# Chunked attention and two dense layers on one core: the scores of the third and fourth pairs of heads move behind the transposes and values of the first and second

## The diff under test

Only TensorE's order in the prelude differs. The third pair's scores come behind the first pair's values, the fourth pair's scores behind the second pair's values, and the warming matmuls are regrouped: 12, 3, 6, 3, 6 where there were 8, 6, 3, 5, 3, 8. No wait is changed in the functions themselves.

```diff
             pe.wait_ge(ident_ready, 1)
-            keep_clock(8)
-            score(2, 2, early=True)
-            keep_clock(6)
+            keep_clock(12)
             turn(0, 0, early=True)
             keep_clock(3)
             values(0, 0, early=True)
-            score(3, 3, early=True)
-            keep_clock(5)
+            score(2, 2, early=True)
+            keep_clock(6)
             turn(1, 1, early=True)
             keep_clock(3)
             values(1, 1, early=True)
-            keep_clock(8)
+            score(3, 3, early=True)
+            keep_clock(6)
             up(0, 0, True, [0])
             up(0, 1, True, [0])
             turn(2, 2, early=True)
```

## What the kernel has to compute

```python
# attention: q, k, v (4, 8, 768, 64), mem_k, mem_v (4, 8, 8, 64); chunk, left, right = 32, 16, 8
for c in range(nc):
    q_c = q[:, :, c_start:c_end]
    k_full = np.concatenate([mem_k, k[:, :, l_start:r_end]], axis=2)
    v_full = np.concatenate([mem_v, v[:, :, l_start:r_end]], axis=2)
    scores = scale * np.matmul(q_c, k_full.transpose(0, 1, 3, 2))
    scores = scores - np.max(scores, axis=-1, keepdims=True)
    a = np.exp(scores)
    a = a / (np.sum(a, axis=-1, keepdims=True) + 1e-09)
    out[:, :, c_start:c_end] = np.matmul(a, v_full)
x = out as (3072, 512)
h = x @ w_in                                  # (512, 2048)
x = (np.maximum(h, 0.0) + alpha * np.minimum(h, 0.0)) @ w_out
h = x @ moe2_w_in
return (h * (1.0 / (1.0 + np.exp(-1.702 * h)))) @ moe2_w_out
```

## Baseline

| what | value |
|---|---|
| time, median of three | 1090.99 us |
| profiled execution: its time, its span | 1091.02 us, 1089.1 us |
| mean granted clock of TensorE | 0.997 |
| PE busy over the span | 1077.1 us (99%) |
| DVE, ACT, POOL busy | 697.1, 404.4, 411.9 us |
| third pair's scores on TensorE | from 10.88 us, after 2.09 us idle for the load of that pair; next work at 11.53 |
| first transposes, first values | from 13.49, from 15.31 us |
| fourth pair's scores on TensorE | from 16.83 us; next work at 17.49 |
| second transposes, second values | from 18.47, from 20.15 us |

### One profiled run, no edit

One profiled execution on the slowest core, in us unless ns is written; L12 is line 12 of the kernel. 1 busy time (PEld: TensorE's weight loads), 2 busy tenths in 40 slices (PEclk: granted clock), 3 DMA queues, 4 the chain that ended last, 5 costly groups with the idle time before them and its releaser, 6 DMA issues.

```text
span 1089.1 us, 21005 instructions
## 1 busy us (share of the span) xinstructions
PE 1077.1 (99%) x8303; PEld 975.4 (90%) x8303; DVE 697.1 (64%) x1006; ACT 404.4 (37%) x674; POOL 411.9 (38%) x320
## 2 busy tenths in 40 slices
PE   8999999999999999999999999999999999999997
PEld 7999999999999999999999988888888888888886
DVE  6665565545646546545536264778887698797778
ACT  4443333333324333333333144344354245344330
POOL 4661332343343333313335223355343373324234
PEclk9999999999999999999999999999999999999999
DMA  8541444535435426323242076666777666676445
GB/s 312 186 177 38 155 157 174 177 106 193 157 117 198 152 92 222 129 95 135 82 175 88 18 263 194 194 194 194 267 223 242 194 192 193 194 250 214 169 138 172
DMA packets 80213, 185.82 MB, mean 171 GB/s; under 512 B 5376, under 2 KB 9472, under 8 KB 80128
## 3 DMA queue, kind: packets, MB, share of 16 engines
q1 hardware_dynamic: 62976, 146.83, 40.9%
q10 hardware_dynamic: 17152, 37.75, 9.4%
HBM read 142.61 MB, written 41.94 MB: 169 GB/s over the span
## 4 chain that ended last, share of the span: by engine, by line
PE 94%; DVE 2%; issue 1%; DMA 1%; ACT 1%; POOL 0%; POOLq 0%; SPq 0%; DVEq 0%; ACTq 0%
PE p_y L1159 8%; PE p_h L1141 8%; PE p_y L1160 8%; PE p_y L1161 8%; PE p_h L1142 8%; PE p_h L1143 8%; PE p_y L1171 6%; PE p_y L1170 6%; PE p_y L1169 6%; PE p_h L1171 4%; PE p_h L1169 3%; PE p_h L1170 3%; PE p_score L1121 2%; PE p_score L1171 2%; PE p_turn L1171 2%; PE p_score L1170 2%
## 5 line engine op out<-in xcount | busy, mean ns | idle before, releaser
L525 POOL TENSOR_TENSOR gs_lo<-hidden,gs_hi 128x1024 fp32r<-128x1024 f32 x60 | 154.4, 2576 | 273.9 <-ACT gs_hi L725 273.9
L455 POOL TENSOR_TENSOR g_lo<-g_raw,g_hi 128x384 fp32r<-128x384 f32 x112 | 120.9, 1079 | 307.6 <-ACT g_hi L600 307.6
L847 DVE TENSOR_SCALAR g_raw<-p_h,alpha_sb 128x384 f32<-128x384 f32 x124 | 76.3, 615 | 211.5 <-PE p_h L1143 209.5
L1159 PE MATMUL p_y<-g_hi,w_hi 128*128 128x384 f32 x512 | 175.9, 344 | 0.0
L1160 PE MATMUL p_y<-g_lo,w_hi 128*128 128x384 f32 x512 | 171.5, 335 | 0.0
L1161 PE MATMUL p_y<-g_hi,w_lo 128*128 128x384 f32 x512 | 171.4, 335 | 0.0
L1141 PE MATMUL p_h<-x_hi,w_hi 128*128 128x384 f32 x496 | 169.7, 342 | 0.0
L1143 PE MATMUL p_h<-x_hi,w_lo 128*128 128x384 f32 x496 | 165.8, 334 | 0.0
L1142 PE MATMUL p_h<-x_lo,w_hi 128*128 128x384 f32 x496 | 165.8, 334 | 0.0
L600 ACT ACTIVATE g_hi<-g_raw 128x384 fp32r<-128x384 f32 x128 | 67.3, 526 | 261.1 <-DVE g_raw L849 261.0
L1169 PE MATMUL p_y<-gs_hi,down_ring 128*128 128x512 f32 x336 | 130.9, 390 | 1.0 <-DVE rest L958 1.0
(11 more groups left out here) (148 smaller groups left out, 2002.1 us busy)
## 6 DMA issues: line engine op xcount, KB each, us to landing
up_ring<-pairs SPq DMA_DIRECT2D x84, 512.0 KB, 4.2
down_ring<-pairs SPq DMA_DIRECT2D x84, 512.0 KB, 4.3
pair_raw<-pair_qkv SPq DMA_DIRECT2D x28, 960.0 KB, 5.5
pairs<-pair_split ACTq DMA_DIRECT2D x16, 1024.0 KB, 5.0
pairs<-pair_split ACTq DMA_DIRECT2D x16, 768.0 KB, 3.6
w_ring<-weights SPq DMA_DIRECT2D x16, 512.0 KB, 3.4
w_raw<-halves ACTq DMA_DIRECT2D x16, 512.0 KB, 6.7
x<-y_out SPq DMA_DIRECT2D x32, 192.0 KB, 3.0
```

The source lines that it names most:

```text
L455: pool.tensor_tensor(g_lo[:, f % GRING, :], g_raw[:, f % 2, :], g_hi[:, f % GRING, :], ALU.subtract).then_inc(g_lo_done, 1)
L525: pool.tensor_tensor(gs_lo[:, j], source, gs_hi[:, j], ALU.subtract).then_inc(gs_lo_pool, 1)
L847: dve.tensor_scalar(g, h, 0.0, alpha_sb[:, f:f + 1], ALU.min, ALU.mult).then_inc(part_done, 1)
L1159: pe.matmul(o, w_hi[:, f, cols], g_hi[:, s, :], start=(f == 0), stop=False)
```

## Timing with the edit

The kernel now needs 0.56% more time.

The changed kernel takes 1097.72 us (median of four runs, 1095.67 to 1098.27), the kernel before in the same comparison 1090.71 us (1090.25 to 1091.44). The medians lie 7.0 us apart. The ratio, estimated from all the runs, is 1.0056 with a 95% interval of 1.0042 to 1.0069, which is a loss of 4.6 to 7.5 us. The profiled execution took 1097.54 us, with a span of 1095.7 us.

The account below looks back on a forecast made before the run. TensorE, gapless from 45 us, was the bound; before that, a chain alternating VectorE's softmax with short TensorE and ScalarE pieces. The sum was 1091.0 + 4.8 = 1095.8 us, range 1093.7 to 1098.3.

Parts of the forecast that it names:

- The late work of TensorE takes the delay whole: From 45 us on TensorE is busy without a gap (25.00 of 25.00 us), so a prelude delay reaches the end almost whole.
- The first pair gains nothing: Prelude: earlier first transposes are copied out only behind the second weight block's split; first values stay at 15.31 to 16.9.
- The third pair's mask 3.1 us later: Prelude, VectorE: third pair's scores follow the first values, taking about 0.6 us; mask at 17.6 instead of 14.44.
- 7.3 us from the third pair's mask to the end of the second values: Prelude: old stretch 14.44 to 21.74 carried over, so second values end near 24.9 and the fourth mask starts at 25.5.
- 3.6 us from the fourth pair's mask to the third pair's probabilities: Prelude: old stretch 19.40 to 23.02 carried over, giving third transposes at 29.1 instead of 24.21.
- the waits at 4.8 us: Third transposes 4.9 us later, or 4.8 with the small slack ahead of the copies; added whole to the kernel time.
- The clock "up to a microsecond or two": New TensorE idle, near 3 us before the second transposes, could lower its granted clock and add up to that much.
- Three warming matmuls fewer return nothing: Prelude, TensorE: the three matmuls dropped fall into idle time, so no time is gained.

## Review

### Why the prediction was right, with two terms mis-sized

The prediction was 0.4% slower, 1095.8 us, in a range of 1093.7 to 1098.3. Measured were 1097.72 us, 7.0 us above the kernel before by the medians; the ratio of the runs is 1.0056. The direction and the range held. The sum put nearly all of the loss on waits and treated the clock as an extra; the measured split is close to half and half. That the total came within 2 us is in part luck, as two errors in it cancelled.

**Main cause.** The scores of the third and fourth pairs start only behind the values of the first and second. So VectorE gets its next mask late. And TensorE, with no scores to do between, stands idle before the first transposes (1.69 us) and before the first values (2.62 us), and then its clock drops to 1.2 GHz while it does the very pieces that the chain waits for. With the changed order and the pauses filled with matmuls on zeros, the kernel took 1094.2 us against 1091.17 us for the kernel before: 3.0 us are the waits. The 3.5 us from there to 1097.72 are the clock. In the changed kernel the granted clock was 0.50 from 15.3 to 23.2 us and the two values took 2.63 and 2.77 us; with the pauses filled it was 1.00 and they took 1.59 us each.

**The late work of TensorE takes the delay whole: right.** It was argued from a stretch that is busy without a gap. VectorE's first operation on the dense layer's result shifted by 6.48 us (34.85 to 41.33) and the profiled span by 6.6 us (1089.1 to 1095.7). The stretch from the third transposes to that operation stayed as it was, 10.64 us before and 10.74 after, as the prediction had it.

**The first pair gains nothing: nearly right.** Its transposes did start earlier, at 11.13 instead of 13.49 us. But ScalarE copies them out only behind a weight split that waited 3.44 us for its load, and the first values began at 14.83 instead of 15.31 us, 0.48 us earlier, as that load came 0.48 us earlier too. Most of what came 2.36 us early went into an idle time of 2.62 us on TensorE.

**The third pair's mask 3.1 us later: right for the wait, short by the clock.** It was 3.96 us later in the changed kernel and 2.81 us later (17.25 for 14.44) with the pauses filled.

**7.3 us from the third pair's mask to the end of the second values, and 3.6 us from the fourth pair's mask to the third pair's probabilities: the step that failed.** Both were carried over from the old trace, with what happened to run beside them there. With the pauses filled and the clock at 1.00 the first took 17.25 to 23.46, 6.2 us, for two reasons. VectorE's two large operations took 0.56 us each where they had taken 0.95 and 0.77, which is 0.6 us. And the copy-out of the second transposes no longer waited behind a weight split on ScalarE: in the kernel before the transposes ended at 18.96 and the copy began at 19.45, with the pauses filled 21.14 and 21.17, which is almost 0.5 us. Before, then with the pauses filled:

```profile
18.39 1.04 ACT L557 ACTIVATE w_hi<-w_ring 128x1024 fp32r<-128x1024 f32 x1
19.45 0.38 ACT L568 ACTIVATE pt<-p_h 128x256 f32<-128x256 f32 x1
```

```profile
19.51 1.04 ACT L557 ACTIVATE w_hi<-w_ring 128x1024 fp32r<-128x1024 f32 x1
21.17 0.38 ACT L568 ACTIVATE pt<-p_h 128x256 f32<-128x256 f32 x1 [0.61 <-PE p_h L1105]
```

From the fourth pair's mask to the third transposes it was 3.34 us. With these stretches the prediction put the waits at 4.8 us; they cost 3.0, and the third transposes came 3.28 us later (27.49 for 24.21).

**The clock "up to a microsecond or two": too small.** It cost 3.5 us, and the sum had it at nothing. The idle time was seen as a risk only before the second transposes (about 3 us). In fact TensorE was already idle in the changed kernel for 1.69 us before the first transposes and 2.62 us before the first values, and worked 2.20 us in the 6.50 us up to 15.3; from there it ran at half clock. The sum should have walked the chain twice, at either clock. The two errors had opposite signs (waits 1.8 us too high, clock 3.5 us too low), which is why the total came within 2 us.

The split has one open end. The kernel before had a low clock of its own, 0.74 from 8.8 to 15.3 us. In the profiled execution with only the fourth pair's scores moved, which runs the same program up to the first values, the clock was 1.00 there and the third pair's mask came 0.83 us earlier. Against a kernel before at full clock the waits could therefore cost up to about 0.8 us more than 3.0, an estimate from these two masks.

**Three warming matmuls fewer return nothing: right.** With 30 of them in the old order the kernel took 1090.43 us against 1091.17 us, a ratio of 0.9996 with an interval of 0.9986 to 1.0006.

The two moves were also tried one at a time. The fourth pair's scores alone moved: 1092.47 us, 1.3 above the kernel before. The third pair's alone: 1094.24 us, 3.1 above it, with first values of 2.77 us. What the third pair's move would cost at full clock was not measured.

The changed kernel's runs spread with the clock: 1095.67, 1097.54, 1097.89 and 1098.27 us at a mean granted clock of 0.996, 0.993, 0.992 and 0.989. With the pauses filled, eight runs lay within 0.55 us.

### What to carry to other kernels

Where two engines alternate on a chain, let the feeding engine make the other one's next input before it turns to its own follow-up work. Here a score block of 0.6 us was placed behind 1.6 us of values, which themselves wait on a copy, and that starved the softmax on VectorE. Work that is started early but must wait for another engine's queue gains nothing and only moves the pause. And price a pause on TensorE twice, as idle time and as the pace of the short pieces after it; a run with the pauses filled by matmuls on zeros tells the two apart.

### What the runs showed of the hardware that was not expected

**The clock falls at pauses of under 3 us each.** In the changed kernel idle times of 1.69 and 2.62 us, with 1.1 us of transposes and warming matmuls between them (11.13 to 12.21), were followed by a granted clock of 0.50. That such sparse work is followed by the lower level agrees with the Trainium skill, page "TensorE: Matmul & The Clock Gate", Part 1: "the default state is throttled, and activity releases the throttle." The kernel with filled pauses, at 1.00 throughout, bears out the second half of the sentence. The small attention matmuls lose as much as the larger ones: 48 of them went from 1.59 to 2.77 us, and six matmuls on zeros (128x384) from 1.31 us, at a granted clock of 1.00 with only the fourth pair's scores moved, to 2.29 us.

**A VectorE operation with two operands in SBUF is slower while GpSimd works.** In the kernel before, the same 128x384 operations took 0.95 and 0.77 us while GpSimd split a weight block:

```profile
14.81 3.10 POOL L449 TENSOR_TENSOR w_lo<-w_ring,w_hi 128x256 fp32r<-128x256 f32 x4 [2.12 <-ACT w_hi L557]
```

```profile
15.68 0.95 DVE L815 TENSOR_TENSOR attn<-attn,pair_shift 128x384 f32<-128x384 f32 x1
17.56 0.77 DVE L826 TENSOR_TENSOR attn<-attn,pair_inv 128x384 f32<-128x384 f32 x1
```

With the changed order and filled pauses they fell between two such splits (14.46 to 17.24 and from 20.63 on) and took 0.56 us:

```profile
14.46 2.78 POOL L449 TENSOR_TENSOR w_lo<-w_ring,w_hi 128x256 fp32r<-128x256 f32 x4 [1.84 <-ACT w_hi L557]
20.63 2.79 POOL L449 TENSOR_TENSOR w_lo<-w_ring,w_hi 128x256 fp32r<-128x256 f32 x4 [3.39 <-ACT w_hi L557]
```

```profile
18.49 0.56 DVE L815 TENSOR_TENSOR attn<-attn,pair_shift 128x384 f32<-128x384 f32 x1
19.97 0.56 DVE L826 TENSOR_TENSOR attn<-attn,pair_inv 128x384 f32<-128x384 f32 x1
```

The Trainium skill, page "SBUF — State Buffer", section "SBUF: two separate sides", says that VectorE operations with two SBUF inputs and GpSimd operations that read SBUF take turns on one shared pair of ports, each holding it for its whole instruction. The rows agree: the VectorE operation is lengthened by 0.2 to 0.4 us, less than one GpSimd instruction of the four that fill 3.10 us, and GpSimd's own four take 3.10 us beside VectorE's operations and 2.78 to 2.79 us without them. No experiment here took GpSimd's work away, so the cause itself rests on this overlap in time.
